# Token rows kept in natural column order, with 128-byte block moves, and expert weights loaded in one transfer for each piece

### What does this kernel compute?

```python
# q, k, v: (4, 8, 576, 64); the attention output becomes x: (2304, 512)
xn = x / sqrt(mean(x*x) + 1e-6) * rms_g
x = (silu(xn @ w_gate) * (xn @ w_val)) @ w_out            # w_gate, w_val (512, 1536)

logits = x @ w_gate2 + log1p(exp(x @ w_noise)) * noise    # (2304, 8)
top2 = two largest of each row, weights by their softmax
for e in range(8):                                        # w1 (8, 512, 1024), w2 (8, 1024, 512)
    out[rows of e] += weight * (relu(x[rows of e] @ w1[e]) @ w2[e])
```

### What does the change do?

In the kernel before, the 512 columns of a row are kept in a permuted order in `y_sb`, the table and `x_row` (feature k*128+s*32+c at column s*128+c*4+k). So a block exchange moves 128 neighbouring floats, and the transposes, the copy to `y_sb` and the last chunk's TensorE transposes read or write with a stride. After the change columns are in natural order: the exchanges move runs of 32 floats (128 B), and transposes and copies are contiguous. Besides, a weight piece is loaded by one DMA (runs of 4 KB for w1, 2 KB for w2) instead of two that take alternate runs of 512 B of w1 and 1 KB of w2. The moves of the hidden values are as before.

```diff
@@ load_y_blocks (16 DMAs for each chunk)
-                        y_blocks[s * BLOCK:(s + 1) * BLOCK, :, q * P:(q + 1) * P],
-                        y_sb[q * BLOCK:(q + 1) * BLOCK, :, s * P:(s + 1) * P]
+                        y_blocks[s * BLOCK:(s + 1) * BLOCK].rearrange("r t (k q c) -> r t k q c", k=KB, c=BLOCK)[:, :, :, q],
+                        y_sb[q * BLOCK:(q + 1) * BLOCK].rearrange("r t (k s c) -> r t k s c", k=KB, c=BLOCK)[:, :, :, s]
@@ load_rows (4 DMAs for each expert tile)
-                rows = xs_dram[bass.ds(row, P), :].rearrange("(q r) (s n) -> s r q n", r=BLOCK, s=BLOCKS)
+                rows = xs_dram[bass.ds(row, P), :].rearrange("(q r) (k s c) -> s r k q c", r=BLOCK, s=BLOCKS, c=BLOCK)
                 for s in range(BLOCKS):
                     sp.dma_start(x_row[s * BLOCK:(s + 1) * BLOCK, buf, :].rearrange(
-                        "r (q n) -> r q n", q=BLOCKS), rows[s]).then_inc(x_row_in[buf], 16)
+                        "r (k q c) -> r k q c", k=KB, c=BLOCK), rows[s]).then_inc(x_row_in[buf], 16)
@@ pe_yT
-                last = nc.tensor.transpose(ps[3 + t][:, k * P:(k + 1) * P], y_sb[:, t, :].rearrange("p (n k) -> p k n", k=KB)[:, k], ident[:])
+                last = nc.tensor.transpose(ps[3 + t][:, k * P:(k + 1) * P], y_sb[:, t, k * P:(k + 1) * P], ident[:])
@@ act_y
-                nc.scalar.copy(y_sb[:, t, :].rearrange("p (s c k) -> p k s c", k=KB, c=BLOCK),
-                               ps[3 + t][:, 0:D].rearrange("p (k s c) -> p k s c", k=KB, c=BLOCK)).then_inc(y_ready, 1)
+                nc.scalar.copy(y_sb[:, t, :], ps[3 + t][:, 0:D]).then_inc(y_ready, 1)
@@ load_expert_piece
-            for odd in range(2):
-                if kind == 0:
-                    src = w1_pieces[bass.ds(at, 1)].rearrange("e p (j o n) -> p (e j) o n", o=2, n=P)[:, :, odd]
-                    to = dst.rearrange("p (j o n) -> p j o n", o=2, n=P)[:, :, odd]
-                else:
-                    src = w2_pieces[bass.ds(at, 1)].rearrange("e p a (o n) -> p (e a) o n", o=2)[:, :, odd]
-                    to = dst.rearrange("p (a o n) -> p a o n", a=2, o=2)[:, :, odd]
-                act.dma_start(to, src).then_inc(expert_in[q % 4], 16)
+            if kind == 0:
+                src = w1_pieces[bass.ds(at, 1)].rearrange("e p f -> p (e f)")
+            else:
+                src = w2_pieces[bass.ds(at, 1)].rearrange("e p a d -> p (e a) d")
+                dst = dst.rearrange("p (a d) -> p a d", a=2)
+            act.dma_start(dst, src).then_inc(expert_in[q % 4], 16)
@@ expert_piece_high
-            act.wait_ge(expert_in[q % 4], 128 * pair + 32 * (q // 4) + 32)
+            act.wait_ge(expert_in[q % 4], 64 * pair + 16 * (q // 4) + 16)
@@ dve_yT
-                nc.vector.transpose(yT_sb[:, t].rearrange("p k (q c) -> p k q c", c=BLOCK),
-                                    y_blocks[:, t, :].rearrange("p (q c k) -> p k q c", k=KB, c=BLOCK)
-                                    ).then_inc(yT_copied, 1)
+                nc.vector.transpose(yT_sb[:, t].rearrange("p k t -> p (k t)"), y_blocks[:, t, :]).then_inc(yT_copied, 1)
@@ dve_xT_turn
-            nc.vector.transpose(BANK_A[:].rearrange("p (k q c) -> p k q c", k=KB, c=BLOCK),
-                                x_row[:, buf, :].rearrange("p (q c k) -> p k q c", k=KB, c=BLOCK)).then_inc(xT_done, 1)
+            nc.vector.transpose(BANK_A[:], x_row[:, buf, :]).then_inc(xT_done, 1)
```

### What did one profiled run look like?

How to read it: one execution, slowest core, us unless ns; L and a number is a source line. 1 busy time by engine, 2 the same in 40 slices (tenths; PEclk the granted TensorE clock), 3 DMA queues, 4 the chain that set the end, 5 groups by cost and what they waited for, 6 DMA issues and landing times.

```text
span 1082.9 us, 19617 instructions
## 1 busy us (share of the span) xinstructions
PE 1043.2 (96%) x5749; PEld 904.4 (84%) x5749; DVE 661.2 (61%) x1302; ACT 335.5 (31%) x724; POOL 388.0 (36%) x358
## 2 busy tenths in 40 slices
PE   8999999999999999999989999999999999999976
PEld 7878999999999999999968877877777887878765
DVE  6887344363463454443447686868776777686754
ACT  7987223342432432431343102030303020200231
POOL 4667990030030120210264507070706051421484
PEclk9999999999999999999999999999999999999988
DMA  7985525311311311211254739594958576655886
GB/s 228 283 256 183 167 88 186 126 59 30 117 59 30 117 58 46 90 50 30 78 174 153 214 119 277 165 272 154 269 156 254 185 235 201 211 163 173 251 287 211
DMA packets 203182, 173.43 MB, mean 160 GB/s; under 512 B 17072, under 2 KB 167488, under 8 KB 203104
## 3 DMA queue, kind: packets, MB, share of 16 engines
q1 hardware_dynamic: 143360, 115.01, 33.5%
q10 hardware_dynamic: 53920, 38.48, 11.6%
q0 software_dynamic: 5824, 18.95, 5.3%
HBM read 105.79 MB, written 62.65 MB: 156 GB/s over the span
## 4 chain that ended last, share of the span: by engine, by line
PE 72%; DMA 12%; DVE 7%; SPq 4%; issue 3%; ACTq 1%; DVEq 0%; ACT 0%
PE bank L905 27%; PE bank L937 14%; PE bank L1094 13%; PE bank L1073 11%; DMA hidden_blocks<-hidden_by_blocks 6%; DMA hidden_by_blocks<-relu 6%; SPq L617 3%; PE bank L849 2%; PE bank L876 2%; DVE hT_high L1867 1%; DVE bank L1852 1%; PE bank L859 1%; DVE relu L1887 1%; PE bank L843 1%; ACTq L1387 1%
## 5 line engine op out<-in xcount | busy, mean ns | idle before, releaser
L905 PE MATMUL bank<-x_parts,mlp_weights 128*128 128x384 f32 x1704 | 309.4, 336 | 0.0
L905 PEld LDWEIGHTS bank<-x_parts,mlp_weights 128*128 128x128 f32 x1704 | 298.5, 188 | 5.4
L1094 PE MATMUL bank<-expert_parts,hT_high 128*128 (+1 forms) x688 | 218.0, 399 | 17.4 <-DVE hT_low L1869 17.4
L1073 PE MATMUL bank<-expert_parts,xT_high 128*128 (+1 forms) x688 | 213.9, 392 | 1.4 <-issue 0.7
L1094 PEld LDWEIGHTS bank<-expert_parts,hT_high 128*128 128x128 f32 x688 | 130.6, 192 | 50.2 <-issue 23.7
L937 PE MATMUL bank<-mlp_weights,hidden_parts 128*128 128x512 f32 x648 | 163.8, 397 | 5.4 <-DVE hidden_parts L1602 5.4
L764 POOL TENSOR_TENSOR expert_parts<-raw_expert_a,expert_parts 128x512 fp32r<-128x512 f32 x64 | 81.5, 1304 | 225.9 <-ACT expert_parts L1403 223.5
L1073 PEld LDWEIGHTS bank<-expert_parts,xT_high 128*128 128x128 f32 x688 | 127.9, 188 | 32.2 <-issue 6.4
L937 PEld LDWEIGHTS bank<-mlp_weights,hidden_parts 128*128 128x128 f32 x648 | 121.0, 189 | 29.4 <-DVE hidden_parts L1602 6.2
L1094 PE MATMUL bank<-expert_parts,hT_low 128*128 (+1 forms) x344 | 136.1, 396 | 0.0
L1073 PE MATMUL bank<-expert_parts,xT_low 128*128 (+1 forms) x344 | 134.0, 390 | 0.0
(11 more groups left out here) (220 smaller groups left out, 1247.9 us busy)
## 6 DMA issues: line engine op xcount, KB each, us to landing
hidden_by_blocks<-relu SPq DMA_DIRECT2D x76, 256.0 KB, 2.5
hidden_blocks<-hidden_by_blocks SPq DMA_DIRECT2D x304, 64.0 KB, 2.1
raw_expert_a<-in_w ACTq DMA_DIRECT2D x64, 256.0 KB, 4.3
raw_expert_b<-in_w ACTq DMA_DIRECT2D x64, 256.0 KB, 4.1
x_row<-routed_rows SPq DMA_DIRECT2D x172, 64.0 KB, 2.0
expert_rows<-y_row SPq DMA_DIRECT2D x43, 256.0 KB, 3.0
expert_rows<-zeros SPq DMA_DIRECT2D x4, 2304.0 KB, 11.3
v_sb<-in_v SPq DMA_DIRECT2D x32, 256.0 KB, 3.7
```

The source lines that it names most:

```text
L905: last = nc.tensor.matmul(bank[:, 0:CHUNK], w_sb[:, i, wp, at:at + P], xp[:, par, part, k, :], start=n == 0, stop=n == 3 * KB - 1)
L1073: last = nc.tensor.matmul(ps[half][:, 0:512], (xTh, xTl)[xp][:, buf, k, :], ew_sb[:, bass.ds(slot, 1), wp, k * F2 + half * 512:k * F2 + ha ...
L1094: last = nc.tensor.matmul(y_bank(t)[:, 0:D], (hTh, hTl)[hp][:, f, :], ew_sb[:, bass.ds(slot, 1), 2 + wp, f * D:(f + 1) * D].rearrange("p a ...
```

### What were the times without the change?

| | |
|---|---|
| median of 3 runs | 1086.11 us (1084.72 to 1090.24) |
| the profiled execution: time, span | 1084.72 us, 1082.9 us |
| TensorE matmul / weight load busy | 1043.2 us (96%) / 904.4 us |
| VectorE busy | 661.2 us (61%) |
| ScalarE, GpSimd busy | 335.5 us, 388.0 us |
| VectorE transpose of `x_row` (43), of `hidden_blocks` (76) | 1094 ns, 721 ns each |
| issue of the 16 `y_blocks` loads of the first such chunk | 11.21 us |
| DMA packets, bytes | 203182, 173.43 MB |
| SyncE's queue q1 | 143360 packets, 33.5% of 16 engines |
| ScalarE's queue q10 | 53920 packets, 11.6% |

### Faster or slower?

Slower: a run takes 1.4% more time than it did.

| | median | runs, lowest to highest |
|---|---|---|
| before | 1085.41 us | 1083.35 to 1090.24 (4) |
| after | 1100.14 us | 1099.44 to 1107.38 (4) |

The ratio is 1.0136, 95% interval 1.0096 to 1.0175: the change costs 14.7 us. The profiled execution after has a span of 1099.7 us.

A forecast was written before the change was run, and what follows sets the result against it. TensorE was taken to bound the touched stages, with the hidden values' DMA loop beside it. 1086 us plus 30 for delayed tiles, less 2 for shorter copies and fewer issues, gave 1114 us, range 1078 to 1155.

The forecast's parts named there:

- TensorE bounds the stage, and shorter transposes bring nothing: Expert stage: a tile is 48 matmuls, 10.9 us; transposes of 721 instead of 1094 ns free VectorE, which is not needed.
- The loop of relu, store, reload, transpose and next relu runs beside TensorE with little to spare: Hidden values' loop through DMA in expert tiles: 10.9 us, as long as TensorE's tile; quiet tiles have about 2 us spare.
- A short packet costs two thirds of a long one: x_row loads on the hidden store's queue: of 3.6 us more per tile at equal packet cost, two thirds taken, 2.4 us.
- Quiet tiles absorb the delay, and some 15 tiles beside the weight loads lose 2 us each: Expert stage: quiet tiles absorb the x_row delay; some 15 of 38 tiles lose about 2 us, 30 us in all.
- The weight loads with longer runs cancel out: Weight loads: perhaps 1 us DMA time saved per tile, counted against short hidden-path packets waiting behind long ones.
- the strongest way to the other side: Short packets cost by bytes, sooner weight loads free the hidden path: most hT_low waits go, about 1072 us; faster 0.14.
- The exchanges of the MLP result at 128 B bring nothing: y_blocks loads: transposes wait 1 us in each of five chunks, minus 1 us of shorter transposes: nothing.

### Why was the prediction right in direction, and what its sum missed?

The kernel became 14.7 us slower (1085.41 to 1100.14 us, ratio 1.0136); 1114 us had been forecast, with 1078 to 1155 as the range. The main cause is SyncE's issue time, the time that its queue is held by issuing a transfer: loading a tile of token rows in 128-byte instead of 512-byte runs takes SyncE 2.90 instead of 1.84 us, and the store of the next tile's hidden values, which TensorE depends on one tile later, is next but one on the same queue. These stores stood behind their relu for 10 us in all before and for 46 us after. The change to natural column order alone cost 22.7 us (1107.57 us), and with the token-row loads alone put back to 512-byte runs (which leaves their columns in the wrong order, and the work the same), nothing was left of that (1083.04 us). Adding just such an issue time to the kernel before, by two more transfers for each tile with the same 512-byte packets, cost 14.3 us; what the rest of the 22.7 us is made of stays open. The longer runs of the weight loads gave 6.8 us back.

- **TensorE bounds the stage, and shorter transposes bring nothing: right.** The transposes of token rows fell from 1094 to 717 ns and ScalarE's copies of the MLP result from 1127 to 592 ns, and the kernel that has both, without the short token-row runs, took 1083.04 us, ratio 0.9989 with 1 in its interval.
- **The loop of relu, store, reload, transpose and next relu runs beside TensorE with little to spare: right.** It is where the time went: TensorE's wait for the turned hidden values rose from 17.4 to 29.8 us, and all its idle time in the expert stage, from the first to the last copy of a result, from 22.6 to 41.2 us. Moving the token-row loads to the inside of this loop, between store and reload, made a tile 13.4 us long and the kernel 1192.95 us.
- **A short packet costs two thirds of a long one: wrong, and the step of the sum that was mis-sized.** The forecast took 37 ns for a packet, the mean of a window, two thirds of that for each short packet more, and so 2.4 us more DMA time for each tile. A 512-byte packet took 28.6 ns and a 128-byte one 12.9 ns; from the queue's total, a packet more cost 7.5 ns, 0.7 us for a tile. The Trainium skill, page "DMA: Bandwidth & Descriptors", section "Specifications", gives 512 B as the smallest transfer at full rate. The trace agrees that 128 B is below it, with a small number: 36.8% instead of 33.5% of the engines' time on that queue; but 512 B was not at the highest rate here: 17.9 bytes in a ns, against 9.9 for packets of 128 B and 24 for those of 2 KB (85.6 ns each).
- **Missing from the sum: the issue.** No term stood for what SyncE itself spends on a transfer, 322 ns for 512-byte runs and 582 ns for four times as many runs, 1.06 us for a tile. The short runs cost 22.7 us, against the 30 of the forecast, in the place on the queue that it named but mostly through another cost than the one it summed; that the two sizes are near each other is partly luck. The same page of the Trainium skill, section "Anatomy of one DMA — SWDGE (gpsimd) path", calls descriptor generation small and says that many descriptors can be emitted before their cost shows. It says so of transfers that GpSimd issues; on SyncE's queue, which it does not describe, this trace has 0.26 us for some 400 runs more in a transfer.
- **Missing from the sum: the clock.** Behind a longer wait TensorE's matmuls ran at the lower granted clock. In the expert stage the same matmuls took 472.8 instead of 466.0 us, 6.8 of the 25.4 us that the stage became longer; in the kernel with two more transfers for each tile 7.8 of 14.2 us.
- **Quiet tiles absorb the delay, and some 15 tiles beside the weight loads lose 2 us each: right in place, not in size.** In quiet tiles the copies of the results stay 10.9 us apart in both kernels. Between 640 and 1030 us, six tiles beside weight loads took 14 to 20 us after, as the one from 833.39 to 853.55 us, and none more than 13.3 before.
- **The weight loads with longer runs cancel out: wrong.** They gave 6.8 us alone (1078.07 us). But it isn't the gain that the strongest way to the other side had in mind, a freed path of the hidden values: the wait for these rose from 17.4 to 22.6 us, and the expert stage took 490.8 against 488.6 us. The gain is ScalarE's, which issues eight transfers in the last MLP chunk while a cast that TensorE depends on waits behind them: idle 10.5 us before, 6.6 us then. TensorE's wait of 3.80 us at that place went, and with it nine matmuls that took 3.84 instead of 2.24 us at the lower clock. Two transfers for each piece, but in long runs, gave the same (1078.40 us), so the length of the runs counts and not the number of transfers. An issue fell from 550 to 340 ns.
- **The exchanges of the MLP result at 128 B bring nothing: right.** The sixteen issues took 11.54 instead of 11.21 us, and the transposes behind them started without a wait, at 194.75 instead of 195.60 us.

### What carries over to other kernels?

The time that an engine's queue spends on issuing a transfer can depend on how it is cut into runs, not only on bytes: here 322 or 582 ns for the same 64 KB. Where a short transfer stands ahead of a critical one in program order, read its row on the issuing engine and add that difference first, before the time of the packets. A prefetch that nobody waits for can still set the pace, if it is issued in the gap between two steps of a dependent loop; look for the largest gap in which that queue has nothing due. A wait of the limiting engine can cost more than its own length: read the granted clock of the matmuls behind it. And a change with two parts needs both timed alone: here +22.7 and -6.8 us hid in one +14.7.

### What was not expected of the hardware?

- Issue on SyncE: 322 ns for 64 KB in 128 runs of 512 B, 582 ns for the same bytes in 512 runs of 128 B. On ScalarE: 550 ns for 256 KB in runs of 512 B or 1 KB, 340 ns in runs of 2 KB.
- But the exchanges within SBUF went from 96 runs of 512 B to 384 of 128 B for 598 and 620 ns. The number of runs alone doesn't give the issue time; which form of the pattern does, stays open.
- Where a packet of 512 B is cut into four of 128 B: 7.5 ns for each packet more, averaged over the launch. A packet took 28.6 ns for 512 B and 12.9 ns for 128 B from DRAM (700 to 1000 us), and 30.3 and 12.3 ns within SBUF (the first exchanges).
- Not every wait lowers the clock: after one of 3.80 us nine matmuls took 3.84 us instead of 2.24 (granted clock 0.56 in the mean), after one of 3.43 us at the same place, in the kernel with natural order alone, they took 2.34 us.
